# One fused attention, routing and feed-forward kernel with its compute-nothing matmuls taken out

### What does this kernel compute?

```python
# attention: x [8, 8, 512, 64], state [8, 8, 32, 64]
a = softmax(scale * x @ state.T);  xread = a @ state
a2 = softmax(scale * state @ x.T); sread = a2 @ x
tokens = concatenate([xread, sread], axis=2)          # 4608 rows of 512
# experts: w1 [8, 512, 1024], w2 [8, 1024, 512]
logits = normalised(tokens) @ normalised(expert_emb).T / tau
e = argmax(logits); gate = softmax(logits)[e]
y = gate * (relu(tokens @ w1[e]) @ w2[e])
# gated feed-forward: 512 -> 1536 -> 512
g = y @ w_gate
out = (silu(g) * (y @ w_val)) @ w_out
```

### What was edited?

Every call of `keep_warm` and the helper itself are taken out; all other instructions and waits stay.

```diff
--- before.py
+++ after.py
@@ -920,13 +920,7 @@
             def mm(o, lhs, rhs, start, stop):
                 return pe.matmul(o, lhs, rhs, start=start, stop=stop)
 
-            def keep_warm(n, spare, op):
-
-                for _ in range(n):
-                    mm(spare[:, 0:P], op[:, :], op[:, :], True, True)
-
             pe.wait_ge(consts, 1)
-            keep_warm(14, bank[0], ones)
 
             pe.wait_ge(consts, 9)
             for q in range(2):
@@ -937,7 +931,6 @@
                                      ident[64 * q:64 * q + 64, 64 * q:64 * q + 64])
                     if m % 8 == 7:
                         t.then_inc(prep_p, 1)
-            keep_warm(3, bank[6], ident)
             pe.wait_ge(prep_a, 7)
 
             def turn_embedding():
@@ -998,11 +991,7 @@
 
                 turn(0)
                 turn(1)
-                if fixed(b, 0):
-                    keep_warm(6, bank[6], ident)
-                else:
-                    if fixed(b, 1):
-                        keep_warm(7, bank[3], ident)
+                if not fixed(b, 0):
                     turn_prob2(b - 1)
                 score(0)
                 turn(2)
@@ -1063,9 +1052,7 @@
                     turn_embedding()
                 if not new:
                     pe.wait_ge(xr_sb, (b - 1) * NI)
-                    keep_warm(4, bank[3], ident)
                     turn_prob2(b - 1)
-                    keep_warm(10, bank[3], ident)
                 if old:
                     if new:
                         pe.wait_ge(s1_sb, 2 * b + 1)
@@ -1098,7 +1085,6 @@
                     t = pe.transpose(bank[k][:, q * P:(q + 1) * P], sread_t[:, q, k * P:(k + 1) * P], ident[:, :])
                 t.then_inc(stl_ps, 1)
 
-            keep_warm(8, bank[3], ident)
 
             ohf = oh[:, :, :].rearrange("p e t -> p (e t)")
             pe.wait_ge(prep_a, 9)
@@ -1106,17 +1092,13 @@
             pe.wait_ge(rt, RT_OH)
             mm(bank[1][:, 0:NT * E], ones_r[:, :], ohf, True, True).then_inc(rt_p, 1)
             mm(bank[0][:, 0:NT * E], tri_r[:, :], ohf, True, True).then_inc(rt_p, 1)
-            keep_warm(30, bank[3], ident)
 
             for k in range(4):
                 pe.wait_ge(rt, RT_POS + (2 * k + 2))
                 pe.wait_ge(oh_a_s, k + 1)
                 for t in range(QT[k], QT[k + 1]):
                     m = mm(bank[2][:, 0:MT + 1], oh_b[:, t, :], oh_a[:, t, :], t == 0, t == NT - 1)
-                if k < 3:
-                    keep_warm(4, bank[3], ident)
             m.then_inc(rt_p, 1)
-            keep_warm(17, bank[3], ident)
 
 
             def turn_x(t, r, t0, k):
@@ -1212,12 +1194,10 @@
                     if j == NF - 1 or i == n - 1:
                         t.then_inc(added, 1)
 
-            keep_warm(36, bank[3], ident)
             pe.wait_ge(my_sb, used)
             pe.wait_ge(mx_lo, used + 1)
             for i in range(NI):
                 turn_y(i, i)
-                keep_warm(2 if i < NI - 1 else 8, bank[3], ident)
 
             def group(g, par):
                 n = tiles_of(g)
```

### What did one profiled run look like?

One profiled execution on the slowest core, in us unless ns is written; L12 is line 12 of the kernel. 1 busy time (PEld: TensorE's weight loads), 2 busy tenths in 40 slices (PEclk: granted clock), 3 DMA queues, 4 the chain that ended last, 5 costly groups with the idle time before them and its releaser, 6 DMA issues.

```text
span 1537.4 us, 23921 instructions
## 1 busy us (share of the span) xinstructions
PE 1499.7 (98%) x7626; PEld 1264.3 (82%) x7627; DVE 471.5 (31%) x751; ACT 425.4 (28%) x715; POOL 205.0 (13%) x291
## 2 busy tenths in 40 slices
PE   8999889999899999999999999999999999999998
PEld 8788868888778888878888888888888888888887
DVE  4777712224354242324412112122121121211211
ACT  5554412224344243323321121211212112112121
POOL 3323350110000110321101001010010110100000
PEclk9999799999999999999999999999999999999999
DMA  5663651114263241123310010000100001001000
GB/s 111 164 178 83 213 158 42 49 43 139 71 231 113 85 156 46 52 85 112 92 35 14 7 38 18 28 15 14 35 14 35 14 14 35 14 8 37 5 28 15
DMA packets 97194, 101.74 MB, mean 66 GB/s; under 512 B 41048, under 2 KB 65112, under 8 KB 97120
## 3 DMA queue, kind: packets, MB, share of 16 engines
q1 hardware_dynamic: 85872, 71.60, 15.5%
q0 software_dynamic: 5920, 19.40, 4.4%
q10 hardware_dynamic: 5328, 9.70, 1.7%
HBM read 71.32 MB, written 29.36 MB: 65 GB/s over the span
## 4 chain that ended last, share of the span: by engine, by line
PE 91%; POOL 2%; DVE 2%; issue 2%; ACT 2%; DMA 1%; ACTq 0%; DVEq 0%; POOLq 0%; SPq 0%
PE banks L921 85%; PE banks L1139 2%; PE banks L1128 1%; PE banks L1201 1%; POOL w_lo L591 1%; POOL prob L575 1%; PE banks L983 1%; PE banks L968 0%; ACT prob L782 0%; PE banks L1042 0%; PE banks L1021 0%; ACT xrow L742 0%; DMA orow<-ys,cur_idx 0%; DVE junk L1295 0%; ACT w_hi L830 0%
## 5 line engine op out<-in xcount | busy, mean ns | idle before, releaser
L921 PE MATMUL banks<-xt_hi,gv_hi 128*128 128x512 f32 (+1 forms) x864 | 329.3, 381 | 0.1
L921 PE MATMUL banks<-xt_hi,gv_lo 128*128 128x512 f32 (+1 forms) x864 | 326.4, 378 | 0.0
L921 PE MATMUL banks<-xt_lo,gv_hi 128*128 128x512 f32 (+1 forms) x864 | 326.2, 378 | 0.0
L1555 DVE TENSOR_TENSOR hm<-hm,banks 128x512 f32<-128x512 f32 (+1 forms) x108 | 71.1, 659 | 554.6 <-PE banks L921 554.1
L921 PEld LDWEIGHTS banks<-xt_hi,gv_lo 128*128 128x128 f32 x864 | 162.5, 188 | 30.5
L921 PEld LDWEIGHTS banks<-xt_hi,gv_hi 128*128 128x128 f32 x864 | 162.6, 188 | 30.0 <-issue 0.5
L921 PEld LDWEIGHTS banks<-xt_lo,gv_hi 128*128 128x128 f32 x864 | 162.7, 188 | 29.5
L900 ACT ACTIVATE hm<-banks 128x512 f32<-128x512 f32 (+1 forms) x108 | 62.0, 574 | 361.4 <-PE banks L921 355.1
L921 PE MATMUL banks<-o_hi,ht_hi 128*128 128x512 f32 x408 | 159.1, 390 | 0.9 <-DVE ht_lo L1557 0.8
L921 PE MATMUL banks<-o_lo,ht_hi 128*128 128x512 f32 x408 | 158.9, 389 | 0.0
L921 PE MATMUL banks<-o_hi,ht_lo 128*128 128x512 f32 x408 | 158.8, 389 | 0.0
(11 more groups left out here) (201 smaller groups left out, 1838.4 us busy)
## 6 DMA issues: line engine op xcount, KB each, us to landing
raw_a<-in_moe_w SPq DMA_DIRECT2D x48, 256.0 KB, 4.5
raw_b<-in_moe_w SPq DMA_DIRECT2D x48, 256.0 KB, 5.5
ys<-yrow ACTq DMA_DIRECT2D x37, 256.0 KB
x_in<-in_x SPq DMA_DIRECT2D x32, 256.0 KB, 4.5
w_raw<-in_moe_w SPq DMA_DIRECT2D x32, 256.0 KB, 4.2
x<-xrow SPq DMA_DIRECT2D x32, 256.0 KB, 4.2
out<-orow SPq DMA_DIRECT2D x32, 256.0 KB, 2.3
raw_gv<-in_moe_w_gate SPq DMA_DIRECT2D x10, 256.0 KB
```

The costliest lines, as they stand in the source:

```text
L921: return pe.matmul(o, lhs, rhs, start=start, stop=stop)
L1555: dve.tensor_tensor(hm[:, 0:n * P], hm[:, 0:n * P], bank[1][:, 0:n * P], ALU.mult).then_inc(hmul, 1)
```

### What were the times without the change?

| | |
|---|---|
| time, median of 3 runs | 1539.25 us (1537.71 to 1540.25) |
| span of the profiled execution | 1537.4 us |
| TensorE busy with matmuls | 1499.7 us, 98% of the span, 7626 records |
| VectorE, ScalarE, GpSimd busy | 31%, 28%, 13% |
| share of the chain that ended last | TensorE 91%, GpSimd 2%, VectorE 2%, ScalarE 2%, DMA 1% |
| matmuls of the identity by keep_warm | 294 records, the last at 679.9 us |
| matmuls of ones by keep_warm | 28 records, at 1.1 to 6.4 us |

### Did it help?

Change in run time: +0.41%.

The changed kernel takes 1546.05 us (median of 4 runs, 1545.01 to 1547.16) against 1539.74 us before, measured beside it (4 runs, 1537.71 to 1540.25): a ratio of 1.0041, 95% interval 1.0027 to 1.0056. It is 6.3 us slower. The profiled execution took 1545.01 us and has a span of 1543.3 us, 5.9 us more than before.

A forecast was written before the change was run, and what follows sets the result against it. The prediction took TensorE alone to bound the long stages, with the change acting in the seams between them. Its terms, -3.6 + 2.4 + 2.4 = +1.2 us, gave 1540.4 us, range 1535 to 1546.

The forecast's parts named there:

- The other fillers: Fillers outside the routing, the first scores and the feed-forward's first group: said to end before their wait does, removal giving nothing.
- strongest way to slower: End of the attention and first expert tiles also start cold, two more times 2.4 us, giving 1545.2 us; slower 0.36.
- one cold start: At the first scores, TensorE starting cold after the fillers are gone was to lose about 2.4 us.
- The routing: Between the four one-hot products, twelve fillers lie on the chain; without them 3.6 us come free, at little loss.
- The seam ahead of the feed-forward: Feed-forward's first group starts cold after some 8 us of waiting for gathered rows, which 36 fillers covered: +2.4 us.
- The first expert tiles: Experts' first tiles after the routing: in the way to slower they start cold too, +2.4 us.

### Why was the prediction wrong?

The forecast was no change, +1.2 us to 1540.4 us; the kernel became 6.3 us slower, 1546.05 us. The main cause is that without the attention's fillers real work on the chain runs at half clock at the start of the attention and in its last batch: with only these 44 matmuls put back the kernel took 1537.16 us in place of 1546.05 us.

The step that failed is "The other fillers end before what they precede is ready; taking them out gives nothing." It judged a filler by the time that it takes, and left out what it does for the work behind it. In the last batch four fillers stood in a wait that ends with GpSimd and ten in one that ends with VectorE, so they cost nothing (from the token rows ahead of them to the state rows behind them it is 10.06 us with and without them). That much was right; but without them TensorE waited 1.9 and 2.8 us with 1.1 us of work between, the granted clock went to 0.52 for the next 10 us, and the last batch's state rows, transposes and token rows took 6.98, 1.71 and 4.78 us on the chain; before, the state rows had taken 3.79 us and the token rows 3.98 us. The stretch from the state rows to the routing is 15.93 us in place of 11.62 us: 4.31 us. With only the start's fillers back it was still 16.51 us; with only the last batch's back it was 11.62 us again. That last kernel as a whole took 1545.13 us, only 0.9 us less than the changed one: in its trace a later start, the feed-forward and the seam ahead of it took the rest back, in part by two pauses of TensorE whose cause is open. With the start's fillers in place the same 14 were worth 4.5 us of the time (1541.69 to 1537.16 us). The prediction had named a cold end of the attention as its strongest way to slower, but at 2.4 us, the price of one warming-up at the start of the kernel. The price here isn't that of one warming-up: it is half the clock for as long as the real work in the stretch takes, and nearly all of it was on the chain. That strongest way, with the first expert tiles cold as well, came to 1545.2 us, near the measured time, but not by its terms: the end cost 4.31 us and not 2.4 us, and the first tiles gave 1.58 us back.

The start was mis-sized. The prediction charged one cold start of 2.4 us at the first scores, and 2.41 us is what the lag was at the first probabilities. But TensorE had just waited 2.72 us for GpSimd there, with no fillers in that wait, and the second batch began at half clock as well: 4.49 us by the last batch in this trace. In the other traces without the start's fillers the work was slow from 11.5 to some 33.6 us without a break, and the lag was larger, 5.96 us with only the last batch's fillers back. With the start's fillers back alone it was 0.0 us in the trace, and the time was 1541.69 us. With all 44 back it was 1.40 us, in an execution whose first transposes were slow all the same (1.72 us in place of 1.09 us) and whose fillers then outlasted their wait.

The routing was right. 12 fillers between the products that build the table of rows stood on the chain, and 3.6 us were to come free; it was 3.48 us in the changed kernel, and with those 12 alone taken out of the kernel before the time fell by 3.8 us to 1535.49 us. The products run no slower without them: the clock was at 0.50 there with the fillers too.

The seam ahead of the feed-forward was charged with 2.4 us; the two traces show 1.31 us. But the stretch took 37.08 us in the kernel before and 36.4 to 36.5 us in the two others with the 50 fillers around the gather of the rows, and 38.2 to 39.4 us in the five without, so the charge was about right.

The first expert tiles, which the prediction's way to slower had at +2.4 us, gave 1.58 us back. Before, the clock fell just as their products came free behind GpSimd's weight splitting (0.66 from 210 to 215 us, products of 8.69 us); after, it was at 1.00 for them (215 to 220 us), and the same products took 7.10 us. All traces without the fillers behind the routing's first products have 30.2 to 30.5 us from the copy of the row table to the same hidden transposes in the experts, the two with them 31.8 to 31.9 us. Which of these fillers moves the fall of the clock was not tried alone.

Two terms were in no forecast. The last 24 products of the experts ran 1.66 us longer, at half clock for part of them, after a wait of 2.07 us that is as long before and after, with no fillers in reach ahead of it. The other traces, with the same instructions there, have near 5.7 or near 7.35 us, so whether the clock falls there differs from trace to trace; it isn't shown to belong to the change. The feed-forward's rest was 0.90 us shorter, within what the traces differ by there (829.2 to 832.2 us).

Sum of the trace: +4.49 (start) +4.31 (end of the attention) -3.48 (routing) -1.58 (first expert tiles) +0.02 (the other tiles) +1.66 (last expert products) +1.31 (seam) -0.90 (feed-forward) = +5.83 us, for 6.3 us between the medians.

### What carries over to other kernels?

A matmul that computes nothing is judged by its place. One in a wait that another engine ends costs nothing as long as it ends before the wait does, and is worth the half clock that it spares the real work behind it; in one execution the start's fillers ran slowly themselves, outlasted their wait and cost 1.5 us. One between two pieces of work on the chain costs what it delays the second by, and here bought nothing, as the clock was down there with it: 12 took three times 1.70 us of the chain and cost 3.5 us. So ask for each place in the timeline what ends the wait, whether the work behind is on the chain, and what the granted clock is there: taking out 12 of 161 made this kernel 3.8 us faster, all 161 made it 6.3 us slower.

### What did the runs show of the hardware?

The granted clock of the profile can't be trusted at the start of an execution. From 11.5 to 13.5 us it reads 1.00 in both traces, while the changed kernel's first transposes take 1.97 us for eight records that took 1.09 us before. With only the last batch's fillers back it reads 1.00 from 0 to 40 us, and such transposes take 1.97 us at 11.55 us and again at 28.63 us. The durations are the better witness. The Trainium skill (TensorE: Matmul & The Clock Gate, Seeing it yourself) warns that the records of the clock's changes have been seen unreliable; this fits it.

Fillers of 8 columns were slower than fillers of 128: 4.27 us for ten beside 2.40 us, since the clock was at 0.50 around the former and at 1.00 around the latter. At half clock the width made no difference to their length: the former are 20 records at 0.21 us each, and between the routing's products, with the clock at 0.50, eight records of 128 columns stand 1.70 us, 0.21 us each (176.33 to 178.03 us).

In VectorE's routing chain two steps on 8 columns take some 2.3 us each where their likes take 0.2 us: both steps of the table `e_adj` before (2.24 and 2.38 us in the chain), the two steps `e_nt` and `e_cum` ahead of them after (2.24 and 2.28 us). They are the steps that run while GpSimd runs two instructions of weight splitting: GpSimd is at these from 164.18 to 168.93 us before and from 172.68 to 177.32 us after, and the slow steps last from 164.34 to 168.97 us and from 172.82 to 177.35 us. In all eight traces it is so, whichever two steps it hits, though none of them reads what GpSimd writes there. So some 4 us of the routing's chain are VectorE beside GpSimd's splitting, with the change and without; no run moved the splitting elsewhere, so that the one holds up the other is argued from these times and not tried.
